# Halves of the first layer's products laid over the slots of a fused attention and two-layer kernel

### What does this kernel compute?

```python
# attention on 4 batches x 8 heads, 576 positions, 64 columns a head
scores = scale * np.matmul(q, k.transpose(0, 1, 3, 2))
thresh = np.max(scores, axis=-1, keepdims=True) - tau
scores = np.where(scores >= thresh, scores, -1e9)
attn = softmax(scores);  out = np.matmul(attn, v)
# x: 2304 tokens x 512, from out
g = np.maximum(x @ w_in, 0) ** 2;  x = g @ w_out          # first layer, 2048 hidden
h = x @ w2_in;  g = h * tanh(log1p(exp(h)))               # second layer, 2048 hidden
return g @ w2_out
```

### Which lines change?

The products of a step become four units: two halves of the first product and two halves of the second product of two steps before (six matmuls each). The units of all steps form one row, and `units_in` says how many of them a slot takes: four, but three in slots 41 to 147 that weigh a chunk, and in slot 147. `rectify` stands on ScalarE ahead of the exponential, behind it or behind the copies, by the place in the slot at which the first product ends. The first slot of a block of 16 steps follows from the row.

```diff
-BEGIN = [40, 58, 76, 94, 112, 130, 147, 163, 179]
-BESIDE = 6
-STEP_AT = {BEGIN[b] + f + (f // 8 if b < BESIDE else 0): (b, f) for b in range(NB1) for f in range(FT)}
+FIRST_SLOT, ALONE = 40, 148
...
+def units_in(s):
+
+    if s < FIRST_SLOT:
+        return 0
+    if FIRST_SLOT < s < ALONE and (weighing_at(s) is not None or s == ALONE - 1):
+        return 3
+    return 4
+
+
+UNIT_AT = [0]
+while UNIT_AT[-1] < 4 * (STEPS + LAG2):
+    UNIT_AT.append(UNIT_AT[-1] + units_in(len(UNIT_AT) - 1))
+SLOT_OF = [s for s in range(len(UNIT_AT) - 1) for _ in range(units_in(s))]
+BEGIN = [SLOT_OF[4 * FT * b] for b in range(NB1)]
...
+def units_at(s):
+
+    return range(UNIT_AT[s], UNIT_AT[s + 1]) if s + 1 < len(UNIT_AT) else range(0)
+
+
 def step_at(s):
 
-    if s in STEP_AT:
-        b, f = STEP_AT[s]
-        return FT * b + f
+    for u in units_at(s):
+        if u % 4 == 1 and u // 4 < STEPS:
+            return u // 4
     return None
+
+
+def place_in_slot(s):
+
+    return 4 * step_at(s) + 1 - UNIT_AT[s]
...
-        READ_AT = {BEGIN[b + 1] + (0 if b + 1 < BESIDE else 1): b for b in range(NB1 - 1)}
-        READ_AT[BEGIN[-1] + FT + LAG2 - 1] = NB1 - 1
+        READ_AT = {SLOT_OF[4 * (FT * (b + 1) - 1 + LAG2) + 3]: b for b in range(NB1)}
...
+                i = step_at(s)
+                if i is not None and place_in_slot(s) == 0:
+                    rectify(i)
                 if s < TILES:
                     exponential(s)
+                if i is not None and place_in_slot(s) == 1:
+                    rectify(i)
...
-                i = step_at(s)
+                if i is not None and place_in_slot(s) > 1:
+                    rectify(i)
                 if i is not None:
-                    rectify(i)
                     high_square(i)
...
-            def first_product(i):
+            def first_product(i, half):
...
-                for t in range(DT):
+                for t in range(2 * half, 2 * half + 2):
...
-                i = step_at(s)
-                if i is not None:
-                    first_product(i)
-                if second_step_at(s) is not None:
+                for u in units_at(s):
+                    if u % 4 < 2 and u // 4 < STEPS:
+                        first_product(u // 4, u % 4)
+                    if u % 4 == 2 and second_step_at(s) is not None:
+                        first_product2(second_step_at(s))
+                    if u % 4 >= 2 and u // 4 >= LAG2:
+                        second_product(u // 4 - LAG2, u % 4 - 2)
+                if second_step_at(s) is not None and not units_at(s):
                     first_product2(second_step_at(s))
-                i = step_at(s - LAG2)
-                if i is not None:
-                    second_product(i)
```

More of the change, by code:

```diff
@@ L65 @@
 EARLY2 = 2
-BEGIN2 = BEGIN[-1] + FT - EARLY2
-SLOTS = BEGIN2 + NB * FT + LEAD + 1
 def tile_at(k):
@@ L98, in chunk_weighed @@
     return w[0] if w is not None and w[1][-1] == QT - 1 else None
+def units_in(s):
[9 more added lines that the diff above has]
+BEGIN = [SLOT_OF[4 * FT * b] for b in range(NB1)]
+BEGIN2 = BEGIN[-1] + FT - EARLY2
+SLOTS = BEGIN2 + NB * FT + LEAD + 1
+def units_at(s):
+    return range(UNIT_AT[s], UNIT_AT[s + 1]) if s + 1 < len(UNIT_AT) else range(0)
 def step_at(s):
-    if s in STEP_AT:
-        b, f = STEP_AT[s]
-        return FT * b + f
-    return None
+    for u in units_at(s):
+        if u % 4 == 1 and u // 4 < STEPS:
+            return u // 4
+    return None
+def place_in_slot(s):
+    return 4 * step_at(s) + 1 - UNIT_AT[s]
 def second_step_at(s):
@@ L981, in weigh @@
                 mm.then_inc(out_ready, 1)
-            def first_product(i):
+            def first_product(i, half):
                 b, f = i // FT, i % FT
[L985 to L992, removed]
-                for t in range(DT):
+                if half == 0:
+                    if b == 0:
+                        pe.wait_ge(w_in_low, f + 1)
+                    if f == 0:
+                        pe.wait_ge(x_split, DT * (b + 1))
+                    if i == 0:
+                        pe.wait_ge(out_summed, WHOLE_CHUNKS)
+                    if i > 0:
+                        pe.wait_ge(relu_ready, i)
+                for t in range(2 * half, 2 * half + 2):
                     cols = slice(f * 2 * DM + t * P, f * 2 * DM + (t + 1) * P)
@@ L996, in first_product, with second_product @@
                                  x_hi[:, b % 2, t, :], x_lo[:, b % 2, t, :], t == 0, t == DT - 1)
-                mm.then_inc(hidden_ready, 1)
-            def second_product(i):
+                if half == 1:
+                    mm.then_inc(hidden_ready, 1)
+            def second_product(i, half):
                 b, f = i // FT, i % FT
[L1001 to L1006, removed]
+                if half == 0:
+                    pe.wait_ge(g_split, i + 1)
+                    if b == 0:
+                        pe.wait_ge(w_out_low, f + 1)
+                    if i == 0:
+                        pe.wait_ge(masked, WHOLE_TILES)
+                if f == 0 and b > 0 and half == 0:
                     pe.wait_ge(first_acc_read, b)
+                if f == 0 and b > 0 and half == 1:
                     pe.wait_ge(second_acc_read, b)
                 at = i % GRING1
-                for t in range(DT):
+                for t in range(2 * half, 2 * half + 2):
                     cols = slice((2 * f + 1) * DM + t * P, (2 * f + 1) * DM + (t + 1) * P)
@@ L1014, in second_product @@
                                  skip_group_check=True)
-                mm.then_inc(g_used, 1)
+                if half == 1:
+                    mm.then_inc(g_used, 1)
             def first_product2(k):
```

### What did one profiled run look like?

The page is one execution under the profiler, slowest core; times in us unless marked ns, Lnnn a source line. Parts: engine busy times, 40 slices in busy tenths (PEclk is TensorE's granted clock), DMA queues, the critical chain, the costliest instruction groups (busy, mean ns, idle before and its releaser), DMA issues.

```text
span 1139.8 us, 21020 instructions
## 1 busy us (share of the span) xinstructions
PE 1103.7 (97%) x7472; PEld 1037.7 (91%) x7472; DVE 766.0 (67%) x1977; ACT 643.9 (56%) x1230; POOL 587.4 (52%) x657
## 2 busy tenths in 40 slices
PE   5989899999999999999999999999999999999998
PEld 4777899999999999999999999988999999999997
DVE  5777677677677677776731014688787877878775
ACT  5777665656566565656543325555555555555554
POOL 5887887675866677676644446422222222222222
PEclk9999999999999999999999999999999999999999
DMA  5453322122222212121010203320101001010000
GB/s 145 128 157 104 105 63 70 51 62 74 58 54 59 61 49 79 44 70 52 21 51 10 93 2 125 116 84 1 56 1 56 1 1 56 1 56 1 29 1 28
DMA packets 72969, 64.81 MB, mean 57 GB/s; under 512 B 26016, under 2 KB 58272, under 8 KB 72864
## 3 DMA queue, kind: packets, MB, share of 16 engines
q1 hardware_dynamic: 67952, 58.45, 17.9%
q10 hardware_dynamic: 4912, 5.01, 1.3%
HBM read 49.28 MB, written 13.63 MB: 55 GB/s over the span
## 4 chain that ended last, share of the span: by engine, by line
PE 83%; DVE 7%; ACT 4%; issue 2%; DMA 2%; POOL 1%; SPq 0%; POOLq 0%; ACTq 0%; DVEq 0%
PE acc L131 8%; PE acc L132 8%; PE acc L133 8%; PE hidden L131 7%; PE hidden L133 6%; PE hidden L132 6%; PE pT L949 6%; PE outs L978 3%; PE outs L979 3%; PE scores L133 3%; PE scores L131 3%; PE scores L132 3%; PE pT L131 3%; PE pT L133 3%; PE pT L132 3%; PE scores L938 3%
## 5 line engine op out<-in xcount | busy, mean ns | idle before, releaser
L541 POOL TENSOR_TENSOR g_lo<-g,g_hi 128x384 fp32r<-128x384 f32 x96 | 97.7, 1017 | 305.9 <-ACT g_hi L572 305.9
L515 POOL TENSOR_SCALAR probs<-probs,inv_sum,flat 128x576 f32<-128x576 f32 x144 | 120.6, 839 | 126.6 <-DVE inv_sum L795 126.1
L131 PE MATMUL hidden<-x_hi,w_hi 128*128 128x256 f32 x576 | 170.9, 297 | 2.9 <-DVE x_lo L820 1.6
L131 PE MATMUL acc<-g_hi,w_hi 128*128 128x256 f32 x576 | 163.9, 285 | 0.2 <-POOL g_lo L536 0.2
L132 PE MATMUL acc<-g_lo,w_hi 128*128 128x256 f32 x576 | 162.9, 283 | 0.0
L133 PE MATMUL acc<-g_hi,w_lo 128*128 128x256 f32 x576 | 162.7, 283 | 0.0
L133 PE MATMUL hidden<-x_hi,w_lo 128*128 128x256 f32 x576 | 162.6, 282 | 0.0
L132 PE MATMUL hidden<-x_lo,w_hi 128*128 128x256 f32 x576 | 162.4, 282 | 0.0
L759 DVE TENSOR_SCALAR_CACHE_REDUCE s_neg<-scores 128x576 f32<-128x576 f32 x126 | 95.0, 754 | 70.1 <-PE scores L939 70.1
L531 POOL TENSOR_TENSOR rg<-rg 128x256 f32<-128x256 f32 x144 | 102.7, 713 | 75.7 <-ACT rg L646 74.8
L572 ACT ACTIVATE pt_hi<-pT 128x640 fp32r<-128x640 f32 x108 | 76.2, 705 | 69.0 <-PE pT L949 65.3
(11 more groups left out here) (116 smaller groups left out, 3082.0 us busy)
## 6 DMA issues: line engine op xcount, KB each, us to landing
k_raw<-kT SPq DMA_DIRECT2D x64, 144.0 KB, 2.9
q_raw<-qT SPq DMA_DIRECT2D x62, 144.0 KB, 3.0
y<-w_in SPq DMA_DIRECT2D x26, 256.0 KB, 2.7
y<-w_out SPq DMA_DIRECT2D x26, 256.0 KB, 3.0
x<-y ACTq DMA_DIRECT2D x9, 512.0 KB, 2.9
x_raw<-x SPq DMA_DIRECT2D x6, 768.0 KB, 5.0
out<-y SPq DMA_DIRECT2D x18, 256.0 KB, 2.4
v_raw<-v SPq DMA_DIRECT2D x32, 128.0 KB, 2.6
```

Of the source, the lines that this page charges most:

```text
L131: pe.matmul(out, a_hi, b_hi, start=first, stop=False, **flags)
L515: pool.tensor_scalar(probs[:, t, :], probs[:, t, :], inv_sum[:, t:t + 1], flat[:, t:t + 1], ALU.mult, ALU.add).then_inc(probs_ready, 1)
L541: pool.tensor_tensor(g2_lo[:, k % GRING, :], g2[:, k % 2, :], g2_hi[:, k % GRING, :].bitcast(F32), ALU.subtract).then_inc(g2_split, 1)
```

### How long did it take before?

| | before |
|---|---|
| median of 3 runs | 1140.54 us (1139.99 to 1141.46) |
| profiled execution | 1141.58 us |
| its span in the profile | 1139.8 us |
| TensorE matmuls busy | 1103.7 us, 97% |
| TensorE weight loads busy | 1037.7 us, 91% |
| VectorE, ScalarE, GpSimd busy | 67%, 56%, 52% |
| TensorE in the chain that ended last | 83% |
| granted TensorE clock | 1.00 |

### What happened to the run time?

The edit cost 0.69% of the run time.

The changed kernel took 1149.49 us, median of six runs (1147.84 to 1151.36), beside 1140.69 us before (six runs): a ratio of 1.0069, 95% interval 1.0057 to 1.0081. It is slower by 8.8 us. The profiled execution, one of the quickest, took 1148.26 us with a span of 1146.5 us, 6.7 us over the span before.

What follows compares the result with a forecast made beforehand. TensorE's nearly unbroken stream in slots 40 to 147 was taken as the bound: 1140.5 less 7.2 us of closed gaps is 1133.3, taken as 1133.7 us for a few new short waits, between 1131.5 and 1137.5 us.

Steps and rivals of the forecast that it cites:

- TensorE's stream bounds this part: Slots 40 to 147: TensorE streams nearly without a break, so its work and few gaps set the end.
- The halves keep their number and their price: Nine slots: 32 halves before and after, matmuls unchanged, so no work won or lost; full slot without weighing keeps 3.96 us.
- The gap of 0.6 us before the transposes of the short slot: After the 3.09 us slot lacking a second product, transposes wait for pt_lo; twelve such gaps, 7.2 us idle, should close.
- A weighing slot of three halves lasts 4.4 us: Weighing slots: 3.96 us less 0.72 for the missing half plus about 1.2 for ten weighing matmuls.
- 0.4 us is enough for new short waits: Slots 40 to 147: a few new short waits may keep some gain, so 1133.7 us instead of 1133.3.
- The strongest way to the other side: ScalarE's copies delayed by moved rectify and squares: two 0.6 us waits in twelve rounds, about 1147.7 us; slower given 0.05.
- The expected gain of about 7 us: Whole kernel: closing the twelve gaps before transposes saves 7.2 us, from 1140.5 to 1133.3 us.

### Why was the prediction wrong?

The main cause, outright: with one half of a product (six matmuls, 0.72 us) fewer in front of it, TensorE arrives at the weighing before VectorE has finished the low part (`pt_lo`) of the tile that the same slot transposed, and in two slots of nine it waits 0.4 to 0.7 us for it. That adds 13.9 us of idle weight loads over 24 places, against 7.8 us that the change does save. With VectorE subtracting `pt_lo` ahead of its mask (the instruction that zeroes the small probabilities of a later tile) in the weighing slots, and nothing else altered, the changed kernel took 1133.55 us instead of 1149.49.

Point by point:

- *TensorE's stream bounds this part, and what is won or lost there arrives at the end.* Right. Of the profiled span 7.6 us were lost up to block 7 of the first layer, and the rest took 507.4 us before and 507.2 us after.
- *The halves keep their number and their price, 32 in nine slots.* Right. A full slot without weighing took 3.94 us, as before.
- *The gap of 0.6 us before the transposes of the short slot closes.* Right. Idle weight loads before transposes fell from 8.4 us (15 times) to 0.6 us (once) between 125 and 630 us.
- *A weighing slot of three halves lasts 4.4 us, none is as short as 3.09 us, so the gaps close, and 0.4 us is enough for new short waits.* This is the step that failed: the new waits, taken at 0.4 us, were 13.9 us. The length of a slot measures the time from one set of transposes to the next, and for that wait the argument held. But `pt_lo` has a second reader inside the slot, the weighing, and its run-up is what lies between transposes and weighing: four halves and the scores before, three halves and the scores after, 0.72 us less. The slack there, from the end of `pt_lo` to the weighing, was 0.9 to 1.1 us in one of the two kinds of slot that came to wait (number 7 modulo 9) and 0.3 to 0.4 us in the other (2 modulo 9) in the trace of before, and was never read; 0.10 us of it can't be used, as a weighing that waits starts 0.10 us after the end of `pt_lo`. Two of the four weighing slots then took 4.9 and 5.2 to 5.5 us where 4.4 and 4.7 us would have done.
- *What else had to happen for the wait.* In the second of these kinds nothing: the mask ahead of `pt_lo` took 1.52 us in one slot before and 1.53 us in the same slot after, `pt_lo` ended 3.52 and 3.53 us behind the start of the transposes, and a slack of 0.42 us doesn't cover 0.72 us. In the first kind 0.80 us to be used would still have been enough for 0.72 us. There the mask took 1.6 to 1.8 us instead of 0.81, beside GpSimd's subtraction of the queries. With that subtraction moved one slot later the mask took 0.87 us in the first kind of slot, its wait was gone, and the kernel took 1137.42 us. With the missing half put back into just the two kinds of slot, and the mask still at 1.82 us in the first, the waits were gone as well (1136.76 us). So in the first kind both parts are needed for the wait. That the half alone did it in the second kind is read from the two traces; no run changed it there with the mask kept as it was.
- *The strongest way to the other side: the moved `rectify` delays ScalarE's copies of the transposed tiles, 1147.7 us.* Two waits in each round did come and its time lies near the measured one, but by luck: the waits stood before the weighing and were for VectorE. With `rectify` put back to its old place the kernel took 1146.95 us and the weighings still waited 13.0 us in sum; no more than the 2.5 us between the two times hang on the move.
- *The size.* The expected gain of about 7 us was real: where the new wait is removed the kernel stands at 0.9942 of the kernel before (0.9927 to 0.9958), and took 1133.55 us, where 1133.7 us had been forecast for the change with hardly a new wait. The new wait cost about 16 us between the medians and 14.6 us between the profiled executions: 13.9 us idle (0.5 us of it left with `pt_lo` first), and for each of the 24 the restart of the stream, in which the next matmul came 0.22 us later instead of 0.15 (24 times 0.07 is 1.7 us, an estimate).

### What carries over to other kernels?

When work is moved from one slot to another, list for every semaphore wait what lies between the signal's cause and the wait, not only the slot's length: a filler that looks like plain load may be what hides a latency of another engine. The question to put to the trace of before is the slack at each wait that ends just in time, since a wait that never shows up in the list of waits can be 0.2 us from showing (here 0.3 us of slack, less the 0.1 us between the signal and the start). Where such a wait appears, moving the one instruction that is waited for ahead of one that nobody needs soon may cost nothing: here it turned a kernel 0.7% slower into one 0.6% faster.

Evening out the load of slots is no end in itself. Four halves in every weighing slot, the opposite distribution, was slower than before too (1144.56 us), with VectorE late in another way: as its trace reads, behind a subtraction that had waited for ScalarE in a short slot. That reading was not tried by itself.

### What did the runs show of the hardware?

The time of one VectorE instruction hung on the order in which it and GpSimd's began. Before, the mask started at 407.97 and GpSimd's subtraction of the queries at 408.15: the mask took 0.81 us and the subtraction 1.92 us. In the changed kernel the subtraction started at 410.49 and the mask at 410.74: the subtraction took 1.43 us and the mask 1.79 us. Each was longer where it began second, by 0.5 us and by 1.0 us. With the subtraction moved to the next slot the mask took 0.87 us. GpSimd's instruction began 1.29 us behind the slot's transposes before and 0.63 us behind them after: a shift of 0.66 us in a neighbour doubled an instruction on an engine that looks only 67% busy. The Trainium skill, page "SBUF — State Buffer", section "Who interferes with whom", says that a VectorE instruction with two SBUF inputs contends with a GpSimd instruction that reads SBUF, and the section "SBUF: two separate sides" has whichever starts first hold the shared ports for its whole length. These two pairs agree with it in the order: the mask reads `s_neg` and `probs`. Another pair doesn't show it: in the other kind of slot the mask began at 387.32 and GpSimd's subtraction of the values at 387.35, and yet the mask took 1.52 us and the subtraction 0.88 us. The profile's spans on GpSimd are rough, so 0.03 us doesn't settle which came first.

The other thing is how the list of waits names this one. The weighing waits on several semaphores, and the list says "issue" for all 25 of its waits; only the start of the weighing, 0.1 us after the end of `pt_lo` in each of them, gives the engine away, and the run with `pt_lo` put first shows it.
